# Which operand stands still in the down products of two chained MLPs

**Profile.** How to read it: one execution, slowest core, us unless ns; L and a number is a source line. 1 busy time by engine, 2 the same in 40 slices (tenths; PEclk the granted TensorE clock), 3 DMA queues, 4 the chain that set the end, 5 groups by cost and what they waited for, 6 DMA issues and landing times.

```text
span 1179.1 us, 26199 instructions
## 1 busy us (share of the span) xinstructions
PE 1174.1 (100%) x10423; PEld 1050.0 (89%) x10423; DVE 873.3 (74%) x1336; ACT 635.8 (54%) x1107; POOL 46.1 (4%) x44
## 2 busy tenths in 40 slices
PE   9999999999999999999999999999999999999998
PEld 8899998998998889988899998888889888888887
DVE  8898787868778686786867769677696776865565
ACT  6657456464563645636455463654636545364565
POOL 7240000000000000000000000000000000000000
PEclk9999999999999999999999999999999999999999
DMA  7311030110202002020020300203002030100001
GB/s 233 100 51 56 3 78 1 39 42 5 75 1 61 19 8 73 1 69 11 9 71 1 76 5 11 69 1 79 1 14 66 2 79 1 21 26 2 14 1 28
DMA packets 80273, 44.29 MB, mean 38 GB/s; under 512 B 54708, under 2 KB 70962, under 8 KB 80048
## 3 DMA queue, kind: packets, MB, share of 16 engines
q1 hardware_dynamic: 80032, 42.62, 14.1%
q10 hardware_dynamic: 144, 0.20, 0.0%
HBM read 30.99 MB, written 11.80 MB: 36 GB/s over the span
## 4 chain that ended last, share of the span: by engine, by line
PE 99%; DMA 0%; SPq 0%; DVE 0%; ACT 0%; issue 0%
PE up_pair L1154 37%; PE acc L1173 25%; PE up_pair L1161 18%; PE acc L1180 17%; DMA window<-in_x_dram 0%; PE acc L1154 0%; PE acc L1466 0%; PE acc L1467 0%; PE acc L1459 0%; PE acc L1460 0%; PE acc L1461 0%; PE acc L1546 0%; PE acc L1161 0%; PE up_pair L1590 0%; PE up_pair L1546 0%; DVE out_rows L829 0%
## 5 line engine op out<-in xcount | busy, mean ns | idle before, releaser
L1154 PE MATMUL up_pair<-in_hi,up_hi 64*128 64x512 f32 x1268 | 351.1, 387 | 0.0
L1154 PE MATMUL up_pair<-in_hi,up_lo 64*128 64x512 f32 x1272 | 351.0, 386 | 0.0
L1154 PE MATMUL up_pair<-in_lo,up_hi 64*128 64x512 f32 x1268 | 350.4, 386 | 0.0
L1173 PE MATMUL acc<-hid_lo,dn_hi 64*128 64x512 f32 x874 | 337.5, 386 | 0.0
L1173 PE MATMUL acc<-hid_hi,dn_hi 64*128 64x512 f32 x874 | 337.5, 386 | 0.0
L1180 PE MATMUL acc<-hid_lo,dn_tail 64*128 64x512 f32 x874 | 337.5, 386 | 0.0
L1173 PE MATMUL acc<-hid_hi,dn_lo 64*128 64x512 f32 x874 | 337.5, 386 | 0.0
L1180 PE MATMUL acc<-hid_hi,dn_tail 64*128 64x512 f32 x874 | 337.4, 386 | 0.0
L953 DVE SCALAR_TENSOR_TENSOR hidden<-hidden,up_pair 128x512 f32<-128x512 f32 x251 | 172.4, 687 | 185.6 <-ACT hidden L632 185.5
L958 DVE TENSOR_TENSOR hid_lo<-hidden,hid_hi 128x512 fp32r<-128x512 f32 x439 | 306.4, 698 | 2.0 <-ACT hid_hi L639 1.5
L632 ACT ACTIVATE hidden<-up_pair,half_col 128x512 f32<-128x512 f32 x251 | 172.9, 689 | 208.9 <-DVE hid_lo L958 146.8
(11 more groups left out here) (190 smaller groups left out, 1424.2 us busy)
## 6 DMA issues: line engine op xcount, KB each, us to landing
window<-in_x_dram SPq DMA_DIRECT2D x24, 288.0 KB
window<-in_x_dram SPq DMA_DIRECT2D x16, 384.0 KB, 4.3
out_dram<-out_rows SPq DMA_DIRECT2D x360, 16.0 KB, 1.5
turned_dram<-in_turned SPq DMA_DIRECT2D x56, 96.0 KB, 3.9
out_main<-turned_dram SPq DMA_DIRECT2D x14, 256.0 KB, 2.8
in_tail<-turned_dram SPq DMA_DIRECT2D x28, 128.0 KB, 3.0
stage<-in_moe_w_out_dram SPq DMA_DIRECT2D x7, 384.0 KB, 3.4
taps<-in_weight_gen_dram SPq DMA_DIRECT2D x1, 1344.0 KB, 6.2
```

The costliest lines, as they stand in the source:

```text
L1154: return nc.tensor.matmul(dst[:, :], w[lane[half], col:col + P], a[lane[half], :], start=first and product == 0, stop=False)
L1173: return nc.tensor.matmul(sums_of(i, n)[0], w[lane[half], k, :], a[lane[half], n % RING, :], start=half == LOW and product == 0 and k == 0 ...
```

**Timings so far.**

| | before |
|---|---|
| median of 3 runs | 1180.81 us |
| profiled execution, its own time | 1180.89 us |
| its span | 1179.1 us |
| TensorE products (PE) | 1174.1 us busy, 100%, 10423 instructions |
| weight loads (PEld, beside PE) | 1050.0 us, 89% |
| DVE | 873.3 us, 74% |
| ACT | 635.8 us, 54% |
| granted TensorE clock, whole span | 1.0 |
| chain that ended last | PE 99% |

**Reference program.**

```python
x = attn(x, weight_gen)                       # B*S = 8192 rows, D = 192
g = x @ w_gate; val = x @ w_val               # 192 x 1536
x = (g * sigmoid(g) * val) @ w_out            # down product of layer 1: 1536 x 192
h = x @ w2_in                                 # 192 x 2048
out = (h * clip(h + 3, 0, 6) / 6) @ w2_out    # down product of layer 2: 2048 x 192
```

**Change tried.** In the down products the activations now stand in the array: a chunk of 128 tokens by 64 features. The weights stream, 192 columns. For a tile that is 3 products x 4 chunks of tokens x 2 halves of rows = 24 half products of 192 columns, where there were 10 of 512. `begin_down` does the four chunks' lower rows for the first bank and upper rows for the second, `finish_down` the other way round. The sums come out token by feature. So out of layer 2 they are copied to `out_rows` (by ACT) and stored with one DMA per block in place of 24. Layer 1's sums, which layer 2 needs as feature by token, are turned by two DVE transposes, four DMAs to DRAM and three back. The up products keep their number and size; the interleaving of up and down products is simpler, one kind after the other. The turn of the output on DVE and TensorE, and the copies that went with it, are gone. Weights' down parts are kept as one array, high and low beside each other.

```diff
-        dn_hi = {1: sb("dn1_hi", [P, N1, P], F32R), 2: sb("dn2_hi", [P, N2, P], F32R)}
-        dn_lo = {1: sb("dn1_lo", [P, N1, P], F32R), 2: sb("dn2_lo", [P, N2, P], F32R)}
-        dn_tail = {1: sb("dn1_tail", [P, N1, P], F32R), 2: sb("dn2_tail", [P, N2, P], F32R)}
+        dn = {1: sb("dn1", [P, N1, 2 * D], F32R), 2: sb("dn2", [P, N2, 2 * D], F32R)}
...
+            def bring_mid(b):
+                by_feature = mid_dram.rearrange("(e f) (t c) -> f e t c", f=SQ, c=P)
+                for t in range(STEPS):
+                    sp.dma_start(by_feature[:, :, t, :],
+                                 mid_turned[t * SQ:(t + 1) * SQ, :].rearrange("f (e c) -> f e c", c=P)
+                                 ).then_inc(s_mid_dram, 16)
+                sp.wait_ge(s_mid_dram, (b + 1) * STEPS * 16)
+                sp.dma_start(mid_main[:, :], mid_dram[0:P, :]).then_inc(s_mid_cols, 16)
+                for half in halves:
+                    sp.dma_start(mid_tail[half, :], mid_dram[P:D, :]).then_inc(s_mid_cols, 16)
...
+            def take_rows(b, bank):
+                if bank == 0:
+                    act.wait_ge(s_down, tile_no(b + 1, TILES - 1) + 1)
+                    wait(act, s_stored, b * STORES)
+                nc.scalar.copy(out_rows[:, bank * ROWS:(bank + 1) * ROWS], bank_sums(2, bank)).then_inc(s_out_rows, 1)
...
+            def turn_mid(b, bank):
+
+                if bank == 0:
+                    dve.wait_ge(s_down, tile_no(b, N1 - 1) + 1)
+                nc.vector.transpose(
+                    mid_turned[:, :].rearrange("p (e b q) -> p e b q", b=P // SQ, q=SQ)[:, :, 2 * bank:2 * bank + 2, :],
+                    bank_sums(1, bank).rearrange("p (b e q) -> p b e q", b=2, q=SQ)).then_inc(s_mid_turned, 1)
...
-            def down_main(half, i, n, product):
+            def sums_of(i, n, c):
+                pair = acc_pair[1 if n < N1 or i == BLOCKS else 2]
+                return pair[:, c // 2, c % 2 * D:(c % 2 + 1) * D]
+
+            def down(rows, i, n, c, product, opens=False, closes=False):
                 y, k, tiles = layer_tile(n)
-                w, a = (dn_hi, dn_lo, dn_hi)[product][y], (hid_hi, hid_hi, hid_lo)[product]
-                return nc.tensor.matmul(sums_of(i, n)[0], w[lane[half], k, :], a[lane[half], n % RING, :],
-                                        start=half == LOW and product == 0 and k == 0,
-                                        stop=half == HIGH and product == 2 and k == tiles - 1)
...
+                tokens = (hid_hi, hid_hi, hid_lo)[product][rows, n % RING, c * P:(c + 1) * P]
+                part = slice(D, 2 * D) if product == 1 else slice(0, D)
+                return nc.tensor.matmul(sums_of(i, n, c), tokens, dn[y][rows, k, part],
+                                        start=opens and k == 0 and c % 2 == 0 and product == 0,
+                                        stop=closes and k == tiles - 1 and c % 2 == 1 and product == 2)
+
+            def down_half(i, n, low_bank):
+                for product in range(3):
+                    for c in range(2):
+                        down(lane[LOW], i, n, 2 * low_bank + c, product, low_bank == 0, low_bank == 1)
+                        mm = down(lane[HIGH], i, n, 2 - 2 * low_bank + c, product, low_bank == 0, low_bank == 1)
+                return mm
+
+            def begin_down(i, n):
+                return down_half(i, n, 0)
+
+            def finish_down(i, n):
+                down_half(i, n, 1).then_inc(s_down, 1)
...
             def gated_step(i, n, p, di, d):
                 at = number[i, "gated", n]
                 up_begin(at)
                 may_finish_downs()
-                down_tail(LOW, di, p, 0)
-                down_main(HIGH, di, p, 0)
-                down_tail(LOW, di, p, 1)
-                down_main(HIGH, di, p, 1)
+                finish_down(di, p)
                 pe.wait_ge(s_halves, at + 1)
                 tail_weights_ready(i, n)
-                low_up(at, 0)
-                down_main(HIGH, di, p, 2).then_inc(s_down, 1)
-                low_up(at, 1)
-                high_up(at, 0)
...
+                for k in range(6):
+                    low_up(at, k)
+                    high_up(at, k)
...
                 may_begin_down(di, d)
-                down_main(LOW, di, d, 0)
-                high_up(at, 5)
-                down_main(LOW, di, d, 1)
-                down_tail(HIGH, di, d, 0)
-                down_main(LOW, di, d, 2)
-                down_tail(HIGH, di, d, 1).then_inc(s_down_half, 1)
+                begin_down(di, d).then_inc(s_down_half, 1)
                 down_steps[0] += 1
...
+            def plain_step(i, j, finishing, ci, c, d):
                 at = number[i, "plain", j]
-                up_begin(at, begun=True)
+                up_begin(at)
                 may_finish_downs()
...
+                for pi, p in finishing:
+                    finish_down(pi, p)
                 pe.wait_ge(s_halves, at + 1)
...
+                for k in range(6):
+                    low_up(at, k)
+                    high_up(at, k)
+                if i == BLOCKS and j == N2 // 2 - 1:
+                    return
+                may_begin_down(ci, c)
+                begin_down(ci, c)
+                down_ready(ci, d)
+                begin_down(ci, d).then_inc(s_down_half, 1)
+                down_steps[0] += 1
```

More of the change, by code:

```diff
@@ L184, in swiglu_hardswish_kernel @@
         acc_pair = {y: ctx.enter_context(nc.psum_tensor(f"acc{y}", [P, 2, COLS], F32)) for y in (1, 2)}
-        acc = {y: (acc_pair[y][:, 0, :], acc_pair[y][:, 1, :]) for y in (1, 2)}
+        ROWS = STEPS * D // 2
         SUMS, TAPS2 = STEPS * D // 2, TAPS // 2
@@ L481, in bring_input @@
                     sp.dma_start(in_tail[half, :], turned_dram[P:D, :]).then_inc(s_in_cols, 16)
-            def store(b):
[L485 to L494, removed]
+            def bring_mid(b):
[8 more added lines that the diff above has]
+                    sp.dma_start(mid_tail[half, :], mid_dram[P:D, :]).then_inc(s_mid_cols, 16)
+            def store(b):
+                sp.dma_start(out_by_p[:, steps_of(b) * D:(steps_of(b) + STEPS) * D], out_rows[:, :]
+                             ).then_inc(s_stored, 16)
             load_window0()
@@ L510, in _ @@
             load_window(2)
-            for q in range(PIECES1 + STAGES, PIECES):
+            MID_AT = PIECES1 + STAGES
+            for q in range(PIECES1 + STAGES, MID_AT):
+                load_piece(q)
+            sp.wait_ge(s_mid_turned, 2)
+            sp.wait_ge(s_w_lo, OWN)
+            bring_mid(0)
+            for q in range(MID_AT, PIECES):
                 load_piece(q)
@@ L532, in _ @@
             bring_input(BLOCKS - 1)
[L533 to L536, removed]
+            for b in range(BLOCKS - 2, BLOCKS):
+                if b == BLOCKS - 1:
+                    sp.wait_ge(s_out_rows, 2 * b - 2)
+                    store(b - 2)
+                sp.wait_ge(s_mid_turned, 2 * b + 2)
+                sp.wait_ge(s_in2_lo, 2 * b)
+                bring_mid(b)
+            sp.wait_ge(s_out_rows, 2 * BLOCKS - 2)
+            store(BLOCKS - 2)
             sp.wait_ge(s_near_rows, 1)
@@ L585, in _ @@
                     k = slice(at, at + CHUNK)
[L586 to L589, removed]
+                    last = nc.gpsimd.tensor_tensor(dn[y][:, k, D:], raw, as_f32(dn[y][:, k, 0:D]), ALU.subtract)
                 last.then_inc(s_w_lo, 1)
@@ L710, in period @@
                         nc.scalar.activation(warm[:, i + 1:i + 2], half_col[:, :], ACT.Exp)
-                    if n == 0 and has_in2:
-                        act.wait_ge(s_mid, i)
+                    at_in2 = 6 if fixed(i, 1) else 0
+                    if n == at_in2 and has_in2:
+                        act.wait_ge(s_mid_cols, i * BROUGHT)
                         nc.scalar.copy(inp[2]["hi"][:, :], mid_main[:, :]).then_inc(s_in2_hi, 1)
-                    if n == 1 and has_in2:
+                    if n == at_in2 + 1 and has_in2:
                         nc.scalar.copy(inp[2]["tail_hi"][:, :], mid_tail[:, :]).then_inc(s_in2_hi, 1)
-                    if n == LAG and has_out:
-                        take_sum2(i - 2)
+                    if n in (LAG, LAG + 1) and has_out:
+                        take_rows(i - 2, n - LAG)
                     if n == N1 + 10 and has_next and not fixed(i, 0):
@@ L721, in period @@
                         input1_tail_hi(i + 1)
-                    if n == N1 + 10 and fixed(i, BLOCKS - 1):
+                    if n == N1 + 11 and fixed(i, BLOCKS - 1):
                         input2_hi_last()
-                    if n == N1 + 11 and fixed(i, BLOCKS - 1):
+                    if n == N1 + 12 and fixed(i, BLOCKS - 1):
                         input2_tail_hi_last()
[L726 to L729, removed]
+                    if n in (N1 + 5, N1 + 6) and fixed(i, BLOCKS):
+                        take_rows(i - 2, n - N1 - 5)
                 if fixed(i, 0):
@@ L756, in _ @@
```

(87 more changed lines are left out.)

266 lines of the change are left out of this document (41 added, 225 removed).

**Predicted.** The prediction took TensorE to bound the kernel, busy 1174.1 of 1179.1 us. From 1181 us it added 85 for weight loads no longer hidden (448 tiles x 0.19) and took off 2 at the end: 1264 us, range 1176 to 1325.

**After the run.** Run time went up by 8.5%.

The changed kernel takes 1280.89 us (median of 5 runs, 1280.57 to 1281.49) against 1180.81 us: the ratio is 1.0848, 95% interval 1.0834 to 1.0863, 100 us slower. The forecast was 1264 us, range 1176 to 1325.

What follows compares the result with a forecast made beforehand.

Steps and rivals of the forecast that it cites:

- TensorE alone to set the time: Whole kernel: TensorE is busy 1174.1 of 1179.1 us; work removed from DVE (74%) and ACT (54%) gives nothing.
- priced the load at 0.11 us: Down products: one weight load occupies its path for 0.11 us, read from the first load in an empty array.
- hidden only behind the product just before it: Down products: the 0.11 us load hides behind today's 0.226 us product, but cannot behind 0.08 to 0.094 us.
- mid's way through VectorE and DMA: Layer 1's sums: turning mid by DMA has about ten tiles of slack and should stay off the path.
- strongest counter-case: Down products: successive loads overlap, so the stream's 0.094 us or less holds; the time is then 1178 us.
- price for that case without the fixed part: Down products: with overlapping loads and no fixed part, 12 x 0.08 = 0.96 us a tile, 1105 us in all.
- the tile's load-bound cost: Down products of one tile: 12 x 0.11 = 1.32 us, 0.19 more than today; +85 us over 448 tiles.
- The end of the kernel: After the last sums at about 1175 us: no turn of the output, which saves some 2 us.

**Why the prediction was right.**

The main cause: with the activations standing in the array, each down product of 192 columns costs 0.11 us, the time of loading the 128 fp32r columns that stand for it, and not the 0.08 us for which its columns stream. For a tile (128 hidden features of 512 tokens) each half of the rows has twelve such products, where it had five of 512 columns at 0.226 us. That is 12 x 0.112 = 1.34 us against 1.13, and over 448 tiles 94 of the 100 us. The proof is that with half of the standing tokens left out, and all columns kept, the kernel fell from 1280.89 to 1190.83 us, while with a third of the columns left out it stayed at 1282.65 us.

- The forecast held TensorE alone to set the time. Right: in the changed kernel its stream of products waited 0.7 us for others in 1279 us.
- It priced the load at 0.11 us from one place in the old trace, where a first load met an empty array and the next load started 0.11 us later. That was a reading of one place, but the right one: it is not the 0.19 us that the profile records as a load's duration. With a third of the columns left out the kernel stayed at 1282.65 us (columns don't count); with half the standing tokens left out it took 1190.83 us (the load counts), at 0.088 us a product; with both, a product took 0.059 us. With the same columns streamed past eight loads in place of twelve it took 1207.03 us.
- It read a load as hidden only behind the product just before it. Right: with the short products dealt out among the long ones the kernel took 1282.38 us, as much as with the two kinds apart.
- It held mid's way through VectorE and DMA to be off the path. Right: with the four writes made twice in each block the time was 1282.07 us.
- Its strongest counter-case, loads that overlap so that only the stream's 0.094 us or less counts, did not occur for fp32r. With the down operands in bf16 the stream does count: products of 192 columns went at 0.083 us, near the 0.080 us of their columns at 2.4 GHz, and the changed kernel took 1162.77 us. Its price for that case without the fixed part, 1105 us, leaves out the 2 us at the end that its other sums take off.

The point value, 1264 us, was 17 us low. The term that was mis-sized is the tile's load-bound cost: 12 x 0.11 = 1.32 us, +0.19 a tile and +85 us in all. Added up over both traces from each product's start to the next, the down products rose by 79 us (508.3 to 587.2) and the up products by 22 (656.5 to 678.4), 101 us together, 0.225 us a tile: twelve products cost 1.36 us. Of these 16 us above the forecast, 9 are the load's pitch itself, 0.1117 us over the last tiles (69 products in 7.71 us) for 0.11. The other 7, some 0.01 us for each run of down products, the sum did not have; no run shows what makes them. The end of the kernel gave 1 us and not 2: from the start of the last down product to the end of the span it is 3.2 us (1275.85 to 1279.1), and it was 4.3 (1174.81 to 1179.1).

The Trainium skill, page "TensorE: Matmul & The Clock Gate", section "LDWEIGHTS (loading the stationary operand)", gives a load as its columns divided by 1.2, in ns, whatever the rows. By that, as an estimate, 128 columns are 107 ns and 64 are 53 ns. These traces agree for fp32r with 128 standing columns, at 0.112 us over 64 rows or 128; for 64 they only show that it is no more than 0.059 us, since the 128 columns that streamed there take 0.053 us themselves at 2.4 GHz. They don't agree for bf16, where products of 192 columns over all rows went at 0.083 us with 128 columns standing (three from 600.07 to 600.32 us in its timeline). The section "Weight-path perf modes — Fast Weight Load (FWL) and DoubleRow" of that page says that loads of 128 weights are sped up unless the type is FP32, which agrees: a bf16 load lasts 0.10 us in these traces and an fp32r load 0.19.

**What to carry to other kernels.**

Before turning the roles of two operands, count loads as well as columns: a product costs the longer of its own stream and the load for the next one, and the pitch of loads can be read where a first load meets an idle array. In this fp32r kernel a load of 128 columns wants some 256 streamed columns in the product before it (an estimate: 256 went at 0.12 us and 192 at the load's 0.112, and nothing between was run); with 192 the saving in columns (2304 for 2560) was more than lost. A narrower standing operand (1190.83 us, with half the sums left out) and more columns for each load (1207.03 us, with sums overlapping) shortened the changed kernel, but not below the 1180.81 us of the kernel before; with all sums kept, only the two-byte type did that (1162.77 us). Dealing short products out among long ones hid no load (1282.38 us).

**What the hardware showed that was not expected.**

- A change between products over half the rows and over all rows is dear: with each tile's down products over whole rows, the same loads and columns and half as many instructions, the kernel took 1398.87 us, 118 us more than in halves for 311 runs, 0.38 us for going over and back. In its trace no load is under way for 0.35 us before the first whole-row load of a run.
- A change from bf16 to fp32r products shows as well: in the changed kernel with bf16 down operands a run of twelve down pairs and the first fp32r product behind it took 1.26 us for an expected 1.22, and with all operands in bf16 nothing was lost there. Each first bf16 load behind fp32r products started only with its own product, after 0.27 us in which no load was under way (621 times, 168.9 us in all). The old kernel with bf16 down operands gained only 1.4 us (1179.23), though its down products went from 0.226 to 0.215 us, which would be 25; where the rest went is not shown.
- A load isn't fetched ahead of a product that has yet to wait on a semaphore, even for TensorE's own earlier products: there it started at 624.79 us, only 0.01 us before its product, where in the changed kernel loads start 0.08 to 0.24 us ahead. The kernel with the wait two short pairs behind what it waits for took 1323.91 us, and with four 1282.38; the trace puts 31 of the 41.5 us at that place.
- With all operands as bf16 pairs (high and low parts, fewer bits than with fp32r) the changed kernel took 1123.08 us, 5% less than the kernel before.
